# Value loads on another queue, plain outputs written in place, a read-back placed earlier, and small copies on another engine, in a fused attention, expert and MLP kernel

## The chip, the cores and the metric

The kernel runs on one core of one Trainium2 chip. The metric is the device time of one execution in microseconds (us), lower is better. The core has five engines with a queue each: TensorE (PE in the profile, PEld for its weight loads), VectorE (DVE), ScalarE (ACT), GpSimd (POOL) and SyncE (SP, which here only issues transfers). They order themselves by semaphores: an instruction's wait holds up all that stands behind it in the same queue.

## The reference

Three parts in a row, all in float32.

```
# attention: 4 batches, 8 heads, 576 positions, head size 64
scores = q @ k.T / 8
mask, heads 0..3 (plain):    0 <= i - j < 32
mask, heads 4..7 (dilated):  0 <= i - j < 128 and (i - j) % 4 == 0
x = softmax(scores + mask) @ v            -> (2304, 512)
# top-1 of 8 experts by cosine similarity; gate = the largest softmax weight
y[n] = gate[n] * (relu(x[n] @ w1[e]) @ w2[e])       # 512 -> 1024 -> 512
# MLP
h = y @ w_in;  out = (h * cos(h)) @ w_out           # 512 -> 2048 -> 512
```

## The kernel before

Attention takes the first 138 us of the span. A loop over the 4 batches holds 12 steps: 4 pairs of heads (p = 0 to 3, plain for p = 0 and 1, dilated for p = 2 and 3), 3 steps (u) for each pair. A step does two tiles of 96 queries for the two heads. The stages of step s are spread over the engines and lag each other:

- PE: mask and scores of step s (L600, L604); where s % 3 is 1, the transposes of the next pair's q (L588); the transposes of the probabilities of step s-1 (L613); probabilities times values of step s-2 (L625); where s % 3 is 1, the transposes of the next pair's k (L588 again). `transposes` first waits until all four loads of that pair, q and k of both heads, have landed (L581). `times_v` waits for the values of its pair where u is 0 (L623).
- DVE: row maximum (L1268) and subtraction (L1271) of step s; then `normalise(b, s - 2)`: denominator (L1291), reciprocal (L1293), product into `osb` (L1295); where s % 3 is 1, half of the k copies out of PSUM into `kT` (L334, called at L1261). A copy is there for each half of the positions and each head, four for a pair.
- ACT: where s % 3 is 1, the q copies (L937); exp of step s (L947); the copy of the transposed probabilities of step s-1 (L953); the other half of the k copies (L942); in steps 6 to 11 of batches 1 to 3 one square sum a step over rows of the previous batch, read from `xtok` (L960).
- POOL: for each pair, once `normalise` has done its third step, the store of `osb` into the DRAM tensor `x_rows`: one transfer (L525) for a plain pair, four (L529) for a dilated one.
- SP: all loads. The order for batch b is: q and k of pair 1; values of pair 0; q and k of pair 2; values of pair 1; q and k of pair 3; `load_rows(b)`; values of pair 2; q and k of the next batch's pair 0; values of pair 3.

`load_rows(b)` waits (L383) until all stores of batch b-1 have landed, and reads that batch's 576 complete rows of `x_rows` back into `xtok` (L386). The last store of batch b-1 can be issued only during step 1 of batch b, because the stages lag. The buffers for q, k, values and `osb` are double, with slot p % 2. Dilated values are loaded in 4 parts for each head (L378), plain ones in 3 (L369 to L373).

After the attention come the routing (L706 on), the expert blocks and the MLP, whose matmuls are on L763 to L765; they aren't touched by the change.

Of the kernel before, what the change touches and what calls it, by code (L numbers as in the profile page):

```python
# [5 lines left out]
ALU = mybir.AluOpType  # L6
# [7 lines left out]
P = 128  # L14
# [7 lines left out]
def fused_kernel(nc, q, k, v, emb, tau, w1, w2, w_in, w_out, out):  # L22
# [29 lines left out]
    STORES = 16 * 5  # L52
# [17 lines left out]
    with ExitStack() as ctx:  # L70
# [73 lines left out]
        def sb2(name, shape, dt=F32):  # L144
            return attention.enter_context(nc.sbuf_tensor(name, shape, dt))
# [9 lines left out]
        osb = [sb2(f"osb{i}", [QT, NT, 2, D]) for i in range(2)]  # L155
# [43 lines left out]
        v_in = [sem(f"v_in{i}") for i in range(2)]  # L199
        tr_done = sem_from("tr_done", 8)  # L200
        tr_out = [sem_from(f"tr_out{i}", 1) for i in range(2)]
        init_v = sem("init_v")
# [8 lines left out]
        inv_done = sem_from("inv_done", 2)  # L211
        norm_done = sem_from("norm_done", 4)
        stored = [sem(f"stored{i}") for i in range(2)]

# [108 lines left out]
        def half_out(copy, p, half, first=False):  # L323

            for h in range(2):
                rows = slice(h * D, (h + 1) * D)
                o = kT[p % 2][rows, h, WINDOW:WINDOW + S]
                i = bank[half + (4 if first else 0)][rows, 0:3 * QT]
                if p % PAIRS < PAIRS // 2:
                    o = o[:, half * 3 * QT:(half + 1) * 3 * QT]  # L330
                else:
                    o = o.rearrange("p (r i) -> p r i", r=DIL)[:, :, half * SEG // 2:(half + 1) * SEG // 2]
                    i = i.rearrange("p (i r) -> p r i", r=DIL)
                last = copy(o, i)  # L334
            last.then_inc(tr_out[half], 1)
# [14 lines left out]
        def _(sp):  # L350
# [9 lines left out]
            def load_v(b, p):  # L360

                slot = p % 2
                sp.wait_ge(pv_done, b * STEPS + 3 * p + 3)
                sp.sem_inc(carrier, 1)
                for h in range(2):
                    vb = v[bass.ds(b, 1), 2 * p + h]
                    if p < PAIRS // 2:

                        sp.dma_start(vw[slot][WINDOW:, 0, h, 0:D], vb[:, 0:QT].rearrange("o p d -> (o p) d")).then_inc(v_in[slot], 16)  # L369
                        later_tiles = vb[:, QT - WINDOW:QT - WINDOW + (NT - 1) * QT].rearrange("o (t p) d -> p (o t) d", p=QT)  # L370
                        sp.dma_start(vw[slot][0:QT, 1:NT, h, 0:D], later_tiles).then_inc(v_in[slot], 16)
                        late = vb[:, QT:NT * QT].rearrange("o (t p) d -> p (o t) d", p=QT)[QT - WINDOW:]
                        sp.dma_start(vw[slot][QT:P, 1:NT, h, 0:D], late).then_inc(v_in[slot], 16)  # L373
                    else:

                        vr = vb.rearrange("o (i a r) d -> r i (o a) d", a=2, r=2)
                        for t, j0, j1, r, i0 in V_PARTS:
                            sp.dma_start(vw[slot][j0:j1, t:t + 4:3, h, 0:D], vr[r, i0:i0 + j1 - j0]).then_inc(v_in[slot], 16)  # L378

            def load_rows(b):  # L380

                for s in range(2):
                    sp.wait_ge(stored[s], b * STORES)  # L383
                sp.sem_inc(carrier, 1)
                last = b - 1 if isinstance(b, int) else within(b - 1, B - 2, "under b > 0")
                sp.dma_start(xtok[:, bass.ds(last * NT, NT), :],  # L386
                             x_rows[bass.ds(last * S, S), :].rearrange("(t p) c -> p t c", p=QT)).then_inc(x_in, 16)
# [16 lines left out]
            with sp.Fori(0, B) as b:  # L404
                for p in range(PAIRS):
                    if p < PAIRS - 1:
                        load_qk(b, p + 1)
                    else:
                        with sp.If(b < B - 1):
                            load_qk(within(b, B - 2, "under b < B - 1"), PAIRS)  # L410
                    if p == 2:
                        before_this(sp, b, lambda: load_rows(b))
                    load_v(b, p)
                    if p == PAIRS - 1:
                        with sp.If(b > B - 2):
                            load_expert(0, 0, 0, 2)
# [30 lines left out]
        def _(pool):  # L447
# [68 lines left out]

            with pool.Fori(0, B) as b:
                for p in range(PAIRS):
                    slot = p % 2

                    pool.wait_ge(norm_done, b * STEPS + 3 * p + 7)
                    o = osb[slot][:].rearrange("p t h c -> p t (h c)")
                    xb = x_rows[bass.ds(b * S, S), 2 * p * D:2 * p * D + 2 * D]
                    if p < PAIRS // 2:
                        pool.dma_start(xb.rearrange("(t p) c -> p t c", p=QT), o).then_inc(stored[slot], 16)  # L525
                    else:
                        xr = xb.rearrange("(i a r) c -> r i a c", a=2, r=2)
                        for t, j0, j1, r, i0 in O_PARTS:
                            pool.dma_start(xr[r, i0:i0 + j1 - j0], o[j0:j1, t:t + 4:3, :]).then_inc(stored[slot], 16)  # L529
# [13 lines left out]

            pool.wait_ge(ids_ready, 1)
# [25 lines left out]
        def _(pe):  # L570
# [45 lines left out]
            def times_v(b, s):  # L616
# [302 lines left out]
        def _(act):  # L919
# [55 lines left out]
            with act.Fori(0, B) as b:  # L975
                for s in range(STEPS):
                    if s % 3 == 1:
                        next_pair(b, s, q_out)
                    exps(b, s)
# [6 lines left out]
                    if s in SQUARE_STEPS:  # L986
                        before_this(act, b, lambda: squares(b, SQUARE_STEPS.index(s)))
            probsT_out(B, -1)

# [225 lines left out]
        def _(dve):  # L1215
# [41 lines left out]
            def k_out(b, p, first=False):  # L1257
# [3 lines left out]
                half_out(cp, p, 1, first)  # L1261
# [12 lines left out]
            def normalise(b, s):  # L1274
# [6 lines left out]
                if u == 0:  # L1281

                    if p >= PAIRS // 2:
                        dve.wait_ge(stored[p % 2], b * STORES + 16)
                    else:
# [8 lines left out]
                dve.wait_ge(inv_done, G(3))  # L1294
                tt(osb[p % 2][:, 2 * u:2 * u + 2, :, :].rearrange("p t h c -> p (t h) c"), o[:, :, 0:D],  # L1295
                   inv[:, s % 2, :].unsqueeze(2).broadcast_to([QT, 4, D]), ALU.mult).then_inc(norm_done, 1)
# [385 lines left out]
```

## Time and profile before

| what | value |
| --- | --- |
| median of 3 runs (lowest, highest) | 855.46 us (854.33, 855.66) |
| profiled execution: its time, its span | 854.68 us, 852.8 us |
| PE busy | 823.2 us, 97% |
| DVE busy | 608.7 us, 71% |
| ACT busy | 489.9 us, 57% |
| POOL busy | 75.7 us, 9% |
| mean granted TensorE clock | 0.994 |

The span is the part of the time in which the engines work; 1.9 us of the profiled execution lie around it. Busy shares are averages over stages that differ: a stage is read from its own windows and its timeline. A matmul's shown duration is longer than the step to the next one, since they are pipelined, so what a group costs PE is read from start to start.

### The profile page before, as it was taken

The page shows a single profiled execution, that of the slowest core. Times are in us where ns is not written, and L with a number is a line of the kernel's source. Part 1 is how long each engine was busy: PE and PEld are TensorE (multiplying, and loading weights), DVE is VectorE, ACT ScalarE, POOL GpSimd, SP SyncE. Part 2 cuts the span into 40 slices and gives each one's busy share as a digit, 9 for nine tenths or more (in the row PEclk, how much of TensorE's full clock was granted, in tenths as well). Part 3 has the DMA queues.
Part 4 walks back from the last instruction along what each step waited for, and adds up shares of the span by engine and source line. Part 5 has one row for each costly group of instructions (what it writes and reads, how often), then busy time and mean ns, then how long its engine had stood idle before and what let it go on. Part 6 is the DMA issues. An engine that isn't in the chain of part 4 may idle for free.

```text
span 852.8 us, 15550 instructions
## 1 busy us (share of the span) xinstructions
PE 823.2 (97%) x5046; PEld 753.6 (88%) x5046; DVE 608.7 (71%) x1187; ACT 489.9 (57%) x948; POOL 75.7 (9%) x129
## 2 busy tenths in 40 slices
PE   7999999989999999999999999999999999999994
PEld 5778787879999999999989999989999998999993
DVE  7888887876555555555577777798777788777762
ACT  4567767644455454444466666676666676666652
POOL 3112112240100000000000000011000003000002
PEclk9999999999999999999999999999999999999998
DMA  7597886255535434434431211223121214122001
GB/s 148 121 223 180 192 192 197 64 151 170 185 124 162 148 123 125 148 128 144 124 100 52 73 63 62 73 89 111 51 75 50 75 49 149 55 70 67 9 1 74
DMA packets 114913, 93.79 MB, mean 110 GB/s; under 512 B 65816, under 2 KB 94488, under 8 KB 114848
## 3 DMA queue, kind: packets, MB, share of 16 engines
q1 hardware_dynamic: 109920, 78.81, 32.5%
q0 software_dynamic: 4928, 14.16, 5.0%
q8 instruction: 35, 0.57, 0.3%
q14 instruction: 30, 0.25, 0.1%
HBM read 83.51 MB, written 9.44 MB: 109 GB/s over the span
## 4 chain that ended last, share of the span: by engine, by line
PE 84%; DVE 6%; issue 3%; DMA 2%; ACT 2%; POOL 1%; another core or an unknown queue 0%; POOLq 0%; DVEq 0%; ACTq 0%; SPq 0%
PE bank L765 24%; PE bank L763 24%; PE bank L764 24%; PE bank L625 2%; PE bank L604 2%; DMA xtok<-x_rows 2%; PE bank L613 1%; PE bank L588 1%; DVE shifted L1271 1%; DVE row_max L1268 1%; PE bank L706 1%; ACT probs L947 1%; PE bank L805 1%; DMA x_rows<-osb 1%; DVE kT L334 1%
## 5 line engine op out<-in xcount | busy, mean ns | idle before, releaser
L763 PE MATMUL bank<-yh,up_l 128*128 128x384 f32 x384 | 129.4, 337 | 0.5 <-DVE yl L1619 0.5
L765 PE MATMUL bank<-yh,up_h 128*128 128x384 f32 x384 | 129.5, 337 | 0.0
L764 PE MATMUL bank<-yl,up_h 128*128 128x384 f32 x384 | 128.9, 336 | 0.0
L765 PE MATMUL bank<-dn_h,hid 128*128 128x512 f32 x288 | 113.9, 396 | 0.0
L763 PE MATMUL bank<-dn_h,hid 128*128 128x512 f32 x288 | 112.5, 391 | 1.4 <-DVE hid L1597 1.4
L764 PE MATMUL bank<-dn_l,hid 128*128 128x512 f32 x288 | 113.8, 395 | 0.0
L1344 DVE TENSOR_TENSOR dn_l<-dn_raw,dn_h 128x512 fp32r<-128x512 f32 (+1 forms) x79 | 71.8, 909 | 54.5 <-ACT dn_h L998 52.5
L1141 ACT ACTIVATE work<-bank 128x384 f32<-128x384 f32 x96 | 47.2, 492 | 79.7 <-PE bank L765 78.7
L998 ACT ACTIVATE dn_h<-dn_raw 128x512 fp32r<-128x512 f32 (+1 forms) x79 | 63.7, 806 | 41.8 <-PE bank L765 41.8
L1153 ACT ACTIVATE work<-work 128x384 f32<-128x384 f32 x96 | 50.5, 526 | 63.8 <-DVE work L1592 61.8
L763 PE MATMUL bank<-xh,up_l 128*128 128x352 f32 x256 | 83.9, 328 | 2.0 <-DVE XS L1479 1.0
L1587 DVE TENSOR_SCALAR work<-work 128x384 f32<-128x384 f32 x96 | 34.7, 362 | 70.7 <-ACT work L1141 70.2
L763 PE MATMUL bank<-hid,dn_l 128*128 128x352 f32 x256 | 82.8, 324 | 0.8 <-issue 0.8
L764 PE MATMUL bank<-hid,dn_h 128*128 128x352 f32 x256 | 82.9, 324 | 0.0
L765 PE MATMUL bank<-xh,up_h 128*128 128x352 f32 x256 | 82.6, 322 | 0.0
L765 PE MATMUL bank<-hid,dn_h 128*128 128x352 f32 x256 | 82.4, 322 | 0.0
L764 PE MATMUL bank<-xl,up_h 128*128 128x352 f32 x256 | 82.2, 321 | 0.0
L1344 DVE TENSOR_TENSOR up_l<-up_raw,up_h 128x512 fp32r<-128x512 f32 (+1 forms) x79 | 71.8, 909 | 8.0 <-ACT up_h L998 7.4
L763 PEld LDWEIGHTS bank<-yh,up_l 128*128 128x128 f32 x384 | 72.2, 188 | 5.2 <-issue 1.1
L1086 ACT ACTIVATE hid<-bank 128x352 fp32r<-128x352 f32 x64 | 29.5, 463 | 80.8 <-PE bank L765 80.4
L764 PEld LDWEIGHTS bank<-yl,up_h 128*128 128x128 f32 x384 | 72.1, 188 | 4.1
L765 PEld LDWEIGHTS bank<-yh,up_h 128*128 128x128 f32 x384 | 72.0, 188 | 0.0
(212 smaller groups left out, 1692.4 us busy)
## 6 DMA issues: line engine op xcount, KB each, us to landing
up_raw<-in_moe_w_dram SPq DMA_DIRECT2D x32, 512.0 KB, 3.6
dn_raw<-in_moe_w_dram SPq DMA_DIRECT2D x32, 512.0 KB, 3.6
up_raw<-in_moe_w_in_dram SPq DMA_DIRECT2D x24, 512.0 KB, 3.4
dn_raw<-in_moe_w_out_dram SPq DMA_DIRECT2D x24, 512.0 KB, 3.6
qn<-in_q_dram SPq DMA_DIRECT2D x32, 144.0 KB, 2.9
kn<-in_k_dram SPq DMA_DIRECT2D x32, 144.0 KB, 3.3
xtok<-x_rows SPq DMA_DIRECT2D x4, 1152.0 KB, 7.6
x_rows<-osb POOLq DMA_DIRECT2D x8, 288.0 KB, 3.5
```

The source lines that it names most:

```text
L334: last = copy(o, i)
L604: last = mm(o[:QT, i * 256:(i + 1) * 256].rearrange("p (h c) -> p h c", h=2), qT[p % 2][:, t * QT:(t + 1) * QT], kT[p % 2][:, :, t * QT:t ...
L625: last = mm(bank[6 + s % 2][:QT, i * VN:(i + 1) * VN], probsT[s % 2][:, i * QT:(i + 1) * QT], vw[p % 2][:, 2 * u + i // 2, i % 2, :], star ...
L763: mm(o, w[1], x[0], start=first, stop=False, skip_group_check=True)
L764: mm(o, w[0], x[1], start=False, stop=False, skip_group_check=True)
L765: return mm(o, w[0], x[0], start=False, stop=last, skip_group_check=True)
L998: A(hi[s][:, rows, :], raw[s][:, rows, :], ACT.Copy).then_inc(w[f"{which}_hi"], 1)
L1086: A(hid[:, f % 4, 0, 0:TB], bank[4 + f % 4][:, 0:TB], ACT.Relu).then_inc(ex_h_hi, 1)
L1141: A(turns, bank[6 + i % 2][:, 0:HR], ACT.Copy, scale=1 / (2 * PI), bias=ROUND).then_inc(turns_ready, 1)
L1153: A(folded, red2, ACT.Abs).then_inc(folded_ready, 1)
L1344: ins = tt(lo[s][:, rows, :], raw[s][:, rows, :], hi[s][:, rows, :], ALU.subtract)
L1587: ts(whole, turns, ROUND, None, ALU.subtract).then_inc(whole_ready, 1)
```

## The change

- Dilated values are loaded from POOL's queue, right behind the plain store of the pair two earlier, with semaphores of their own (`dil_v_in`). SP loads only plain values.
- `normalise` writes plain outputs straight into `xtok`, and their store reads `xtok`. `osb` serves the dilated pairs only, so that `STORES` counts 4 stores of a slot and batch where it counted 5.
- `load_rows(b)` reads back the dilated half of the columns only, and stands ahead of the loads of p = 1 in SP's queue where it stood ahead of the values of p = 2.
- The denominators go to ACT (`denominators`), and so does one of DVE's two k copies (`k_head` signals it).

```diff
-    STORES = 16 * 5
+    STORES = 16 * 4
-        def half_out(copy, p, half, first=False):
-            for h in range(2):
+        def half_out(copy, p, half, first=False, heads=(0, 1), signal=None):
+            for h in heads:
...
-            last.then_inc(tr_out[half], 1)
+            last.then_inc(signal or tr_out[half], 1)
...
-                sp.dma_start(xtok[:, bass.ds(last * NT, NT), :],
-                             x_rows[bass.ds(last * S, S), :].rearrange("(t p) c -> p t c", p=QT)).then_inc(x_in, 16)
+                sp.dma_start(xtok[:, bass.ds(last * NT, NT), DM // 2:],
+                             x_rows[bass.ds(last * S, S), DM // 2:].rearrange("(t p) c -> p t c", p=QT)).then_inc(x_in, 16)
...
                 for p in range(PAIRS):
+                    if p == 1:
+                        before_this(sp, b, lambda: load_rows(b))
                     if p < PAIRS - 1:
                         load_qk(b, p + 1)
...
-                    if p == 2:
-                        before_this(sp, b, lambda: load_rows(b))
-                    load_v(b, p)
+                    if p < PAIRS // 2:
+                        load_v(b, p)
...
+            def load_dilated_v(b, p):
+                slot = p % 2
+                pool.wait_ge(pv_done, b * STEPS + 3 * p + 3)
+                pool.sem_inc(carrier, 1)
+                for h in range(2):
+                    vr = v[bass.ds(b, 1), 2 * p + h].rearrange("o (i a r) d -> r i (o a) d", a=2, r=2)
+                    for t, j0, j1, r, i0 in V_PARTS:
+                        pool.dma_start(vw[slot][j0:j1, t:t + 4:3, h, 0:D], vr[r, i0:i0 + j1 - j0]).then_inc(dil_v_in[slot], 16)
...
                     if p < PAIRS // 2:
-                        pool.dma_start(xb.rearrange("(t p) c -> p t c", p=QT), o).then_inc(stored[slot], 16)
+                        pool.dma_start(xb.rearrange("(t p) c -> p t c", p=QT),
+                                       xtok[:, bass.ds(b * NT, NT), 2 * p * D:2 * (p + 1) * D]).then_inc(plain_stored, 16)
+                        load_dilated_v(b, p + PAIRS // 2)
...
+            pool.wait_ge(plain_stored, B * PAIRS // 2 * 16)
             pool.wait_ge(ids_ready, 1)
...
+                    pe.wait_ge(k_head, b * PAIRS + p + 1)
...
-                    pe.wait_ge(v_in[p % 2], b * (PLAIN_IN + DIL_IN) + (PLAIN_IN if p < 2 else PLAIN_IN + DIL_IN))
+                    pe.wait_ge(v_in[p % 2] if p < 2 else dil_v_in[p % 2], (b + 1) * (PLAIN_IN if p < 2 else DIL_IN))
...
+                act.wait_ge(tr_done, b * 4 * PAIRS + 4 * p + 12)
+                half_out(lambda o, x: A(o, x, ACT.Copy), p, 1, first, (0,), k_head)
+
+            def denominators(b, s):
+                act.wait_ge(pv_done, b * STEPS + (s + 7))
+                act.wait_ge(inv_done, b * STEPS + (s + 3))
+                s %= STEPS
+                A(denom[:, s % 2, :], bank[6 + s % 2][:QT, 0:4 * VN].rearrange("p (a c) -> p a c", a=4)[:, :, D],
+                  ACT.Copy, bias=1e-9).then_inc(denom_done, 1)
...
                         next_pair(b, s, q_out)
+                    if s >= 2:
+                        denominators(b, s - 2)
+                    else:
+                        before_this(act, b, lambda: denominators(b, s - 2))
                     exps(b, s)
...
-                half_out(cp, p, 1, first)
+                half_out(cp, p, 1, first, (1,))
...
-                dve.wait_ge(pv_done, G(7))
-                ts(denom[:, s % 2, :], o[:, :, D], 1e-9, None, ALU.add).then_inc(denom_done, 1)
                 dve.wait_ge(denom_done, G(3))
                 V.reciprocal(inv[:, s % 2, :], denom[:, s % 2, :]).then_inc(inv_done, 1)
```

## Rows read from the trace of the kernel before

**Rows 1.** Busy time in one pair's window: PE, PEld, DVE, ACT, POOL, clock, DMA.

```profile
72.03:79.87 7.84, 7.64 (x66) 6.32 (x64) 7.06 (x18) 5.82 (x14) 2.28 (x5) 1.00 0.92 209
```

**Rows 2.** PE's timeline, batches 1 to 3: start, duration, engine, line, operation.

```profile
52.43 0.66 PE L588 MATMUL bank<-ident,qn 96*128 96x96 f32 x6
...
83.45 1.03 PE L604 MATMUL bank<-kT,qT 128*96 128x256 f32 x4
84.32 0.66 PE L588 MATMUL bank<-ident,qn 96*128 96x96 f32 x6
...
86.52 1.03 PE L604 MATMUL bank<-kT,qT 128*96 128x256 f32 x4
...
88.37 0.38 PE L600 MATMUL bank<-mask,ident_bf 96*96 96x512 bf16 x1
...
89.82 0.55 PE L613 MATMUL bank<-ident,probs 96*128 96x96 f32 x4 [0.20 <-ACT probs L947]
...
95.81 0.82 PE L625 MATMUL bank<-vw,probsT 128*96 128x72 f32 x8
...
115.81 0.66 PE L588 MATMUL bank<-ident,qn 96*128 96x96 f32 x6
```

**Rows 3.** DVE's timeline, steps 4 and 5 of batch 2.

```profile
84.52 0.69 DVE L1268 TENSOR_REDUCE row_max<-bank 96x4 f32<-96x512 f32 x1 [0.26 <-PE bank L604]
...
86.75 0.91 DVE L334 COPY kT<-bank 64x288 f32<-64x288 f32 x2
87.69 0.69 DVE L1268 TENSOR_REDUCE row_max<-bank 96x4 f32<-96x512 f32 x1
```

**Rows 4.** ACT's timeline, step 4 of batch 2.

```profile
86.87 0.81 ACT L942 ACTIVATE kT<-bank 64x288 f32<-64x288 f32 x2
```

**Rows 5.** SP's timeline, batches 1 and 2: start, time to issue, what.

```profile
53.01 0.33 SPq L386 DMA_DIRECT2D xtok<-x_rows  x1
...
75.39 0.87 SPq L357 DMA_DIRECT2D qn<-in_q_dram  x2
76.36 1.01 SPq L357 DMA_DIRECT2D kn<-in_k_dram  x2
...
85.01 0.33 SPq L386 DMA_DIRECT2D xtok<-x_rows  x1
86.12 5.97 SPq L378 DMA_DIRECT2D vw<-in_v_dram  x8
```

**Rows 6.** POOL's timeline, steps 1 to 4 of batch 2.

```profile
79.71 2.58 POOL L529 DMA_DIRECT2D x_rows<-osb  x4 [5.25 <-DVE osb L1295]
87.54 0.76 POOL L525 DMA_DIRECT2D x_rows<-osb  x1 [5.25 <-DVE osb L1295]
```

**Rows 7.** Chain that ended last, one piece in batch 3: start, duration, what.

```profile
116.48 7.50 DMA xtok<-x_rows
```

**Rows 8.** Transfers by issue: count, KB each, median us to landing.

```profile
kn<-in_k_dram SPq DMA_DIRECT2D x32, 144.0 KB, 3.3
...
vw<-in_v_dram SPq DMA_DIRECT2D x32, 40.0 KB, 2.4
```

**Rows 9.** Line L378 alone (dilated values), those issued in 85 to 93.

```profile
DMA to landing us min/median/max: 3.7/5.3/6.4
```

**Rows 10.** Busy time by window, near the start and the end; columns as above.

```profile
8.00:10.00 2.00, 1.78 (x6) 1.25 (x7) 0.00 (x0) 0.38 (x2) 1.69 (x11) 0.72 1.10 193
10.00:12.00 2.00, 2.00 (x6) 1.23 (x6) 1.37 (x2) 0.45 (x1) 1.42 (x8) 0.50 0.53 118
12.00:14.00 2.00, 2.00 (x19) 1.82 (x18) 1.56 (x3) 1.22 (x4) 0.97 (x5) 0.93 0.83 186
...
844.00:846.00 2.00, 0.00 (x0) 0.00 (x0) 0.00 (x0) 0.00 (x0) 0.26 (x1) 0.79 0.45 170
```

**Rows 11.** Groups by shape in 20 to 190: count, busy us, mean ns, idle.

```profile
L953 ACT ACTIVATE probsT<-bank 128x384 f32<-128x384 f32 x46 | 21.9, 475 | 0.3
...
L1009 ACT ACTIVATE logT<-bank 16x192 f32<-16x192 f32 x12 | 3.8, 315 | 1.9 <-PE bank L681 1.2
```

More of the change, by code:

```diff
@@ L154, in fused_kernel @@
         probsT = [sb2(f"probsT{i}", [P, 4 * QT]) for i in range(2)]
-        osb = [sb2(f"osb{i}", [QT, NT, 2, D]) for i in range(2)]
+        osb = [sb2(f"osb{i}", [QT, NT, 2 * D]) for i in range(2)]
         row_max = sb2("row_max", [QT, 2, 4])
@@ L199, in fused_kernel @@
         v_in = [sem(f"v_in{i}") for i in range(2)]
+        dil_v_in = [sem(f"dil_v_in{i}") for i in range(2)]
         tr_done = sem_from("tr_done", 8)
         tr_out = [sem_from(f"tr_out{i}", 1) for i in range(2)]
+        k_head = sem("k_head")
         init_v = sem("init_v")
@@ L210, in fused_kernel @@
         denom_done = sem_from("denom_done", 2)
-        inv_done = sem_from("inv_done", 2)
+        inv_done = sem_from("inv_done", 4)
         norm_done = sem_from("norm_done", 4)
         stored = [sem(f"stored{i}") for i in range(2)]
+        plain_stored = sem("plain_stored")
         x_in = sem("x_in")
@@ L366, in load_v @@
                     vb = v[bass.ds(b, 1), 2 * p + h]
[L367 to L378, printed above, removed]
+                    sp.dma_start(vw[slot][WINDOW:, 0, h, 0:D], vb[:, 0:QT].rearrange("o p d -> (o p) d")).then_inc(v_in[slot], 16)
+                    later_tiles = vb[:, QT - WINDOW:QT - WINDOW + (NT - 1) * QT].rearrange("o (t p) d -> p (o t) d", p=QT)
+                    sp.dma_start(vw[slot][0:QT, 1:NT, h, 0:D], later_tiles).then_inc(v_in[slot], 16)
+                    late = vb[:, QT:NT * QT].rearrange("o (t p) d -> p (o t) d", p=QT)[QT - WINDOW:]
+                    sp.dma_start(vw[slot][QT:P, 1:NT, h, 0:D], late).then_inc(v_in[slot], 16)
             def load_rows(b):
@@ L521, in _ @@
                     pool.wait_ge(norm_done, b * STEPS + 3 * p + 7)
-                    o = osb[slot][:].rearrange("p t h c -> p t (h c)")
+                    o = osb[slot]
                     xb = x_rows[bass.ds(b * S, S), 2 * p * D:2 * p * D + 2 * D]
                     if p < PAIRS // 2:
-                        pool.dma_start(xb.rearrange("(t p) c -> p t c", p=QT), o).then_inc(stored[slot], 16)
+                        pool.dma_start(xb.rearrange("(t p) c -> p t c", p=QT),
+                                       xtok[:, bass.ds(b * NT, NT), 2 * p * D:2 * (p + 1) * D]).then_inc(plain_stored, 16)
+                        load_dilated_v(b, p + PAIRS // 2)
                     else:
@@ L987, in _ @@
                         before_this(act, b, lambda: squares(b, SQUARE_STEPS.index(s)))
+            denominators(B, -2)
             probsT_out(B, -1)
+            denominators(B, -1)
             def weights_hi(w, which, raw, hi, i, J, per, slots_free, parts=1, part=0):
@@ L1280, in normalise @@
                 o = bank[6 + s % 2][:QT, 0:4 * VN].rearrange("p (a c) -> p a c", a=4)
[L1281 to L1285, printed above, removed]
+                if p < PAIRS // 2:
+                    rows = xtok[:, bass.ds(b * NT + 2 * u, 2), 2 * p * D:2 * (p + 1) * D]
+                else:
+                    rows = osb[p % 2][:, 2 * u:2 * u + 2, :]
+                    if u == 0:
                         def slot_stored():
@@ L1289, in normalise @@
                         before_this(dve, b, slot_stored)
-                dve.wait_ge(pv_done, G(7))
-                ts(denom[:, s % 2, :], o[:, :, D], 1e-9, None, ALU.add).then_inc(denom_done, 1)
                 dve.wait_ge(denom_done, G(3))
                 V.reciprocal(inv[:, s % 2, :], denom[:, s % 2, :]).then_inc(inv_done, 1)
-                dve.wait_ge(inv_done, G(3))
-                tt(osb[p % 2][:, 2 * u:2 * u + 2, :, :].rearrange("p t h c -> p (t h) c"), o[:, :, 0:D],
-                   inv[:, s % 2, :].unsqueeze(2).broadcast_to([QT, 4, D]), ALU.mult).then_inc(norm_done, 1)
+                dve.wait_ge(inv_done, G(5))
+                tt(rows.rearrange("p t (h c) -> p t h c", h=2), o[:, :, 0:D].rearrange("p (t h) c -> p t h c", t=2),
+                   inv[:, s % 2, :].rearrange("p (t h) -> p t h", t=2).unsqueeze(3).broadcast_to([QT, 2, 2, D]), ALU.mult).then_inc(norm_done, 1)
             def over_e(x):
```

## The prediction

> **What bounds the kernel now.** I first looked at busy time by window, to find the stage that the change can touch. The attention takes 138 of the 852.8 us, and there a pair of heads takes 7.84 us, of which PE is busy 7.64, DVE 7.06, ACT 5.82 and POOL 2.28 [rows 1]. So PE sets the pace, DVE is close behind, and the other two have room. Then I read PE's timeline for its gaps. A pair has one: scores start at 86.52, and the transposes of their probabilities start only at 89.82, after 0.20 us idle [rows 2]. Between them lie the row maximum, the subtraction and the exp. The row maximum starts at 87.69, since DVE copies k until then [rows 3]. That gap is what a lighter DVE can shorten.
>
> Then I read the transfer queues, since the change reorders them. The loads come early enough today: for batch 2, SP issues q and k of pair 2 from 75.39 to 77.37 [rows 5], and PE transposes them at 84.32 [rows 2], some 4 us after the last of them landed (last issue at about 76.9, 3.3 us to landing [rows 8]: 80.2). The read-back is another matter. SP can issue it only when the stores of the batch before have landed. In batch 2 the last four are issued from 79.71 to 82.29 [rows 6], and the read-back goes out 2.7 us after that, at 85.01 [rows 5], about what a transfer takes to land [rows 8]. In batches 1 and 3 it goes at 53.01 [rows 5] and 116.48, and takes 7.5 us to land [rows 7]; ACT's first square sum of the batch comes close behind it.
>
> **The read-back's new place.** This edit decides the sum. `load_rows(b)` now stands ahead of `load_qk(b, 2)` and `load_v(b, 1)` in SP's queue. What it waits for is not earlier: the last four stores of batch b-1 still go out once step 11 is normalised, which happens in step 1 of batch b. Plain stores no longer count in that wait, but they were never the last. So SP stands at that wait until 53.01, 85.01 and 116.48 of the old time, and q and k of pair 2, which went out at 75.39, are now queued behind it.
>
> When do they land? From the read-back's issue to the next issue is 86.12 - 85.01 = 1.1 us [rows 5]. The four loads are issued over some 2.0 us, the last starting 1.55 us after the first [rows 5]. That one needs 3.3 us to land [rows 8]. Sum: 1.1 + 1.55 + 3.3 = 5.95 us after the read-back's issue, at 58.96, 90.96 and 122.43. PE wants them at 52.43, 84.32 and 115.81 [rows 2]. PE is in order, so the transposes of older probabilities and the products with values stand behind this wait and nothing covers it: 6.5 + 6.6 + 6.6 = 19.8 us. In addition the loads run behind the read-back's own data. Dilated values issued behind the full read-back took 5.3 us instead of 2.4 [rows 8, 9], 2.9 more. Half the bytes give half of that, and the last k load is 2.6 us behind it. I take 0.5 us for each batch, 1.5 in all; the bounds are 0 and 3 x 2.9 = 8.7.
>
> What is late next: SP issues the plain values of pair 1 behind k, from 88.2 on. At no more than the 0.75 us of a dilated issue (5.97 / 8 [rows 5]) the sixth starts at 92.0 and lands at 94.4. PE's product with them stands just ahead of the mask of step 6, which starts 4.05 us after the stalled transposes [rows 2]; so it is wanted some 3.4 us after PE resumes, at 94.4. A tie at the worst, and a lower clock would give it more room: 0.
>
> **The clock after the stall.** PE will stand idle for about 7 us, three times. At the end of the trace the granted clock falls from full (2.4 GHz) to half (1.2 GHz) in a window in which PE does nothing, 844 to 846 [rows 10]. At the start it is at half for (0.28 + 0.50 + 0.07) x 2 x 2 = 3.4 us with PE busy [rows 10]. Work that PE sets then takes twice the time, so each stall costs another 3.4 / 2 = 1.7 us, 5.1 in all; bounds 0 (no fall) and 3 x 3.4 = 10.2 (the stretch is twice as long).
> The Trainium skill (TensorE: Matmul & The Clock Gate, Part 1) says the throttled state is the default and activity lifts it; the rows agree, and by either the term stands.
>
> **The half read.** It lands in some 7.5 / 2 + 1 = 4.8 us instead of 7.5, and is wanted by step 6, which is now later by the stall. The square sums no longer wait. From PE's transposes in one batch to the next is 31.89 and 31.49 us [rows 2], against 4 x 7.84 = 31.36 for undisturbed pairs [rows 1]: 0.53 + 0.13 too much, and as I take it the same 0.13 behind batch 3's. Gain 0.8 us.
>
> **DVE's copies on ACT.** DVE loses 48 denominators and 16 copies of half its 0.91 us [rows 3], about 1 us for each pair. But PE's gap closes only as far as the exp chain lets it. A row maximum that waits for PE starts 84.52 - 83.45 = 1.07 us after its scores [rows 2, 3]; so the one at 87.69 could start at 86.52 + 1.07 = 87.59: 0.1 us a pair, 1.6 us for 16. ACT gains 3 denominators and a copy. A copy of 384 columns takes 475 ns, one of 192 takes 315 [rows 11]: 0.83 ns a column, so one of 4 columns takes 0.16 us by that line and at most 0.3. With 0.2 for each and 0.4 for the k copy, ACT goes from 5.8 to 6.8 us of 7.8 [rows 1]. It fits, but the k copies move: they ended at 86.87 + 0.81 = 87.68 [rows 4], now at 87.68 + 0.25 + 0.4 = 88.33, and PE's next scores want them at 88.37 [rows 2]. That is a tie. I take 0, with bounds of 0 and 0.3 x 16 = 5 us lost. On the other side the whole gap might go. From 88.37 PE issues a mask and scores, at most 0.38 + 0.87 us (0.87 from 83.45 to 84.32), and stands until 89.82 [rows 2]: 0.2 to 0.4 us a pair, up to 6 us gained.
>
> **Dilated values from POOL.** For batch 2 POOL's plain store ends at 88.30. Its issues take 2.58 / 4 = 0.65 us each for nearly the same shapes [rows 6]: the eighth starts at 92.8 and lands 2.4 to 3.4 us later [rows 8], 95.2 to 96.2. The product with them starts at 95.81 [rows 2]. So they come from 0.6 us early to 0.4 late, in each of 8 dilated pairs; I take 0.2 late, 1.6 us, with bounds 0 and, should an issue cost 0.76 as the large store's does, 8 x 1.3 = 10. SP is freed of 5.97 us of issues a pair, which gains nothing, since SP's queue is late only through its wait.
> The Trainium skill (DMA: Bandwidth & Descriptors, Issuing engines are not separate DMA queues) says that another issuing engine saves only sequencer time and the transfers share the same 16 engines; by it too this edit alone brings nothing. No row here has the same load from both queues.
>
> **Plain outputs in place.** The product writes as many elements, and the store moves the same 512 B pieces. `normalise` loses a wait on a store that had landed long before. I price both at 0. The read-back at the end of attention is issued at about 144 and isn't wanted until three quarters of the transposes of rows are through, near 153; halved, it stays hidden. The experts and the MLP are untouched.
>
> **The sum**, against the profiled execution's own 854.68 us, which is 0.8 below the median and inside the spread of the three runs: 854.68 + 19.8 + 1.5 + 5.1 - 0.8 - 1.6 + 0 + 1.6 = 880.3 us.
>
> **Rivals.** (a) The stall is there, but the clock holds, or the gaps close further than I think: 880.3 - 5.1 = 875.2, down to 869 if the exp gap goes too. For it: the rows don't show how long PE must idle for the clock to fall. Against: 7 us is a long gap, and it fell at the start of the trace with PE only lightly used. (b) POOL's values or ACT's k copies are late as well, each pair: 880.3 + 5 to 10, some 887. For it: both are ties on paper. Against: after each stall, and while the clock is low, both have slack. (c) Faster. SP's wait doesn't reach PE, because the last stores of the batch before land in time: they would have to land 6.6 us sooner, by 78 for batch 2, before they are even issued (79.71 [rows 6]). Then only the gains are left: 854.68 - 0.8 - 1.6 = 852.3, to 848 with the full gap. It takes a misreading of the queue's order on my part. (d) No change: a short stall of 1 us a batch against gains of 2.5; from the same numbers hardly possible.
>
> **Chances.** My forecast 0.70, 874 to 886; (a) 0.14; (b) 0.11; (c) 0.04; (d) 0.01. A measurement of this kernel can tell about 0.2%, 1.7 us. Faster 0.04, same 0.01, slower 0.95. The range 871 to 888 leaves out the ends of (a) and (b) and all of (c).
>
> **What the profile after would show.** Right: three idle stretches of PE of 6.5 to 7.5 us ahead of the transposes of q (L588) in step 4 of batches 1 to 3, released by the loads of q or k; in SP's timeline the read-back directly ahead of q and k of pair 2; a granted clock of about 0.5 for some 3 us behind each stretch; batch 0 with nothing of the kind; no wait of the square sums on `xtok`; row maxima that wait for PE, not for DVE. Each undisturbed pair at 7.7 to 7.85 us. Wrong: q and k of pair 2 landed before PE gets there, or stretches far off 7 us; PE waiting for `vw` over 0.5 us in each dilated pair; scores waiting for ACT's k copies; pairs below 7.5 us.

## The result and the profile after

The change makes the kernel slower: 886.88 us (median of 4 runs, 885.89 to 887.93) against 854.89 us (4 runs, 854.21 to 855.66) for the kernel before on the same chip. The ratio is 1.0389, with a 95% interval of 1.0368 to 1.0411. The forecast was 880.3 us, with 874 to 886 for its own mechanism: the sign was right, the loss was some 7 us larger than forecast, and the time lies above that range. The profiled execution took 887.93 us with a span of 886.4 us, where before's took 854.68 us with 852.8.

The page of the profile after, busy times and the two lines of the slices that matter:

```profile
PE 831.0 (94%) x5046; PEld 763.5 (86%) x5046; DVE 597.0 (67%) x1123; ACT 500.8 (56%) x1012; POOL 116.9 (13%) x193
...
PE   7969695898999999999998999999999999999994
...
PEclk9979797899999999999999999999999999999998
```

PE executes the same instructions, but its share falls from 97% to 94%. Three slices of the attention (the third, fifth and seventh) are less busy, and the clock line dips in the same three and once more in the eighth, where the attention ends. PE's timeline after shows what they are; L598 is the line that was L588:

```profile
45.83 0.66 PE L598 MATMUL bank<-ident,qn 96*128 96x96 f32 x6
...
61.50 1.22 PE L598 MATMUL bank<-ident,qn 96*128 96x96 f32 x6 [7.92 <-DMA kn<-in_k_dram]
...
71.52 0.66 PE L598 MATMUL bank<-ident,qn 96*128 96x96 f32 x6
...
79.11 0.66 PE L598 MATMUL bank<-ident,qn 96*128 96x96 f32 x6
...
86.69 0.66 PE L598 MATMUL bank<-ident,qn 96*128 96x96 f32 x6
...
102.31 1.22 PE L598 MATMUL bank<-ident,qn 96*128 96x96 f32 x6 [7.86 <-DMA kn<-in_k_dram]
...
144.85 1.22 PE L598 MATMUL bank<-ident,qn 96*128 96x96 f32 x6 [9.52 <-DMA kn<-in_k_dram]
...
158.64 0.90 PE L636 MATMUL bank<-vw,probsT 128*96 128x72 f32 x8 [0.91 <-DMA vw<-in_v_dram]
```

Each row of L598 marks a pair, so a pair is read from one to the next. In batches 1, 2 and 3 the transposes of pair 2's q wait 7.92, 7.86 and 9.52 us for a k load. Undisturbed pairs take 79.11 - 71.52 = 7.59 and 86.69 - 79.11 = 7.58 us, where before took 7.84 [rows 1]. The pair behind a stall takes 71.52 - 61.50 = 10.02 us, and in batches 2 and 3 10.10 and 9.32. Batch 0 has no such wait.

SP's timeline after, where the wait comes from (batch 2):

```profile
83.58 0.41 SPq L374 DMA_DIRECT2D vw<-in_v_dram  x1
94.46 0.33 SPq L382 DMA_DIRECT2D xtok<-x_rows  x1
95.05 0.87 SPq L360 DMA_DIRECT2D qn<-in_q_dram  x2
96.01 2.14 SPq L360 DMA_DIRECT2D kn<-in_k_dram  x2
98.38 0.77 SPq L370 DMA_DIRECT2D vw<-in_v_dram  x1
```

SP issues nothing for 10.5 us, then the read-back, then q and k directly behind it. Before, q and k went out 9.6 us ahead of the read-back [rows 5]. How long those two k loads took from issue to landing, after:

```profile
DMA to landing us min/median/max: 5.5/5.6/5.7
```

It was 3.3 us before [rows 8]. And POOL's timeline after, the stores that SP waits for (batch 2, then batch 3), with the values between them:

```profile
90.00 2.58 POOL L538 DMA_DIRECT2D x_rows<-osb  x4 [5.00 <-DVE osb L1320]
107.23 0.76 POOL L532 DMA_DIRECT2D x_rows<-xtok  x1 [14.64 <-DVE xtok L1320]
108.07 5.12 POOL L522 DMA_DIRECT2D vw<-in_v_dram  x8
...
130.89 1.19 POOL L538 DMA_DIRECT2D x_rows<-osb  x2 [5.00 <-DVE osb L1320]
133.75 1.27 POOL L538 DMA_DIRECT2D x_rows<-osb  x2 [1.67 <-issue]
```

In batch 3 the four stores are split by a pause of 1.67 us, in which POOL waited for nothing that the profile shows.

Busy time by window after: an undisturbed pair, then 2 us pieces inside and behind the stall of batch 1 (columns as in rows 1):

```profile
79.11:86.70 7.59, 7.59 (x65) 6.39 (x64) 6.27 (x13) 6.61 (x21) 3.99 (x7) 1.00 0.48 120
54.00:56.00 2.00, 0.00 (x0) 0.00 (x0) 0.98 (x2) 0.00 (x0) 0.00 (x0) 1.00 0.50 120
56.00:58.00 2.00, 0.00 (x0) 0.00 (x0) 0.00 (x0) 0.00 (x0) 0.00 (x0) 0.56 1.22 267
...
64.00:66.00 2.00, 2.00 (x12) 1.86 (x12) 0.97 (x3) 1.36 (x4) 0.00 (x0) 0.50 0.57 112
66.00:68.00 2.00, 2.00 (x17) 1.65 (x17) 0.84 (x3) 0.81 (x3) 1.50 (x3) 0.88 0.49 114
```

PE is busy for all 7.59 us of the undisturbed pair. With PE idle since about 53.6, the granted clock is still full in 54 to 56 and falls to half (1.2 GHz) in 56 to 58. PE resumes at 61.50, and the clock comes back only within 66 to 68, some 5 us later. In batch 3 it is back some 3.5 us after PE has resumed.

**Where the time went**, from the starts of L598 and of the first transposes of rows behind the attention. From one row of L598 to the next in a stalled pair: 61.50 - 45.83 = 15.67, then 15.62, then 17.27 us. Less 7.59 each, that is 25.8 us of stall. The pairs behind them took 10.02, 10.10 and 9.32 us, 6.7 too much. The values came late in two dilated pairs, 0.67 and 0.91 us: 1.6. Up to the first q transposes of the loop this execution lost 13.38 - 11.90 = 1.5 (six transposes there took 1.19 us where before they took 0.69), and the end of the attention about 1. Against that stand about 4 us for the shorter pairs and the square sums' wait. Sum: 25.8 + 6.7 + 1.6 + 1.5 + 1 - 4 = 32.6. The spans differ by 33.6; the rest lies behind the attention, where after's clock is at half once more (0.50 in 170 to 174; before's read 1.00 at its own end of the attention, 136 to 158).

The 1.5 us of the start are not the change's. Kernel e, which is after once more, reaches the same transposes at 10.70, and kernel b, whose start is before's, at 13.65: the start of one kernel can differ by 2.7 us from one execution to the next, which is as much as the runs of most kernels here are apart. The clock column doesn't show it. In after's start it reads 1.00 in 12 to 14, while the six transposes at 13.38 take 1.17 us, where they take 0.66 later:

```profile
12.00:14.00 2.00, 2.00 (x8) 1.41 (x7) 1.24 (x3) 0.63 (x1) 1.15 (x6) 1.00 0.84 188
```

### The profile page after: what moved, and what is told of

Same layout as the page of the kernel before. It is cut to its first block, busy times and chain, and to the rows that moved or that the text cites. A ratio compares the mean times of both kernels' runs of the same rounds, so it can differ in the third digit from the quotient of the medians.

```text
span 886.4 us, 15723 instructions
## 1 busy us (share of the span) xinstructions
PE 831.0 (94%) x5046; PEld 763.5 (86%) x5046; DVE 597.0 (67%) x1123; ACT 500.8 (56%) x1012; POOL 116.9 (13%) x193
## 4 chain that ended last, share of the span: by engine, by line
PE 83%; DMA 4%; DVE 4%; issue 4%; ACT 2%; POOL 1%; SPq 1%; POOLq 0%; DVEq 0%; ACTq 0%
PE bank L776 24%; PE bank L774 24%; PE bank L775 24%; PE bank L615 3%; PE bank L636 3%; DMA kn<-in_k_dram 2%; PE bank L598 2%; PE bank L624 1%; PE bank L717 1%; PE bank L816 1%; DMA vw<-in_v_dram 1%; PE bank L611 1%; DMA x_rows<-osb 1%; DVE row_max L1295 1%; DVE shifted L1298 1%
## 5 line engine op out<-in xcount | busy, mean ns | idle before, releaser
L573 POOL DMA_INDIRECT out_dram<-osb,id_now x18 | 19.8, 1098 | 561.7 <-ACT osb L1194 546.9
```

The costliest lines, as they stand in the source:

```text
L573: pool.indirect_dma_start(out=out, out_offset=bass.IndirectOffsetOnAxis(ap=id_now[:, 6 * m + c:6 * m + c + 1], axis=0), in_=osb2[:, c, :], ...
```

## The experiments

Each ratio is against the kernel before, run on the same chip in the same series. The kernel before had medians of 853.41 us for a to d (9 runs), 853.29 for e to h (25) and 853.18 for i to k (23).

### a. The read-back where it stood before

All of the change, but with `load_rows` back in its old place:

```diff
                 for p in range(PAIRS):
-                    if p == 1:
-                        before_this(sp, b, lambda: load_rows(b))
                     if p < PAIRS - 1:
                         load_qk(b, p + 1)
...
+                    if p == 2:
+                        before_this(sp, b, lambda: load_rows(b))
```

> The kernel after, with the read-back alone moved back behind q and k of pair 3 (its old place, p = 2); it still reads only the dilated half. Theory 1 (nearly all of the loss is SP's wait standing ahead of q and k of pair 2): the three idle stretches and the low clock behind them go, and some 32 to 35 us come back, 852 to 856 us. Theory 2 (POOL's value loads and the denominators in ACT's queue cost a good part too): stays above 860 us.

Measured: 858.10 us (6 runs), ratio 1.0049 (1.0027 to 1.0072). The waits for k are gone, and 886.88 - 858.10 = 28.8 of the 32 us with them. The time lies just above the 852 to 856 us expected of theory 1. But it is not faster than before, though its pairs take 7.58 to 7.59 us. One place in the trace of this kernel says why: SP's timeline, the landing of POOL's eight value issues of batch 3, and PE's wait for them:

```profile
118.42 0.42 SPq L391 DMA_DIRECT2D up_raw<-in_moe_w_dram  x1
```

```profile
DMA to landing us min/median/max: 5.9/6.2/6.8
```

```profile
130.08 1.11 PE L636 MATMUL bank<-vw,probsT 128*96 128x72 f32 x8 [3.63 <-DMA vw<-in_v_dram]
```

Four loads of expert weights, 512 KB each, used to stand in SP's queue behind the dilated values of batch 3 and went out at 131.46. With the values gone from that queue they go out at 118.42, while POOL is issuing the values (from 118.99), which then need 6.2 us instead of some 2.4 [rows 8]. The clock falls there as well. Kernel f tests this.

### b. The early read-back alone

The kernel before, with only `load_rows(b)` (full width) moved to p == 1, ahead of `load_qk`: the same two lines of diff in the other direction.

> The kernel before, with the read-back of all columns alone moved ahead of the loads of p = 1. Theory 1: three stalls of 8 to 10 us and about 2 us of low clock each, and a full read-back in front of the loads that costs 1 to 2 us more each than the half one: 854.9 + 3 x (9 + 2 + 1.5) = 892 us, at least 885. Theory 2: 870 us or less.

Measured: 890.09 us (4 runs), ratio 1.0424 (1.0400 to 1.0449). PE's timeline at the start and in batch 1, and the landing of batch 2's two k loads:

```profile
13.65 1.17 PE L588 MATMUL bank<-ident,qn 96*128 96x96 f32 x6
...
65.14 1.22 PE L588 MATMUL bank<-ident,qn 96*128 96x96 f32 x6 [10.35 <-DMA kn<-in_k_dram]
```

```profile
DMA to landing us min/median/max: 8.4/8.4/8.5
```

This edit alone costs 36.7 us, more than the whole change, as expected (at least 885 us). Behind the half read k takes 5.6 us to land, behind the full one 8.4.

### c. The wait early, the data late

After, but SP only waits for the stores at p == 1; the read-back itself is issued in its old place. This leaves the queueing and takes the read-back's data away from in front of q and k.

```diff
-                        before_this(sp, b, lambda: load_rows(b))
+                        before_this(sp, b, lambda: rows_stored(b))
...
+                    if p == 2:
+                        before_this(sp, b, lambda: load_rows(b))
```

> The kernel after; SP still waits for the stores in the new place, but issues the read-back itself only behind q and k of pair 3. It tells the wait in the queue from the read-back's data in front of the loads. If the data is why k took 5.6 us to land and 2.1 us to issue where 3.3 and 1.0 were expected: each stall is 2.5 to 3.5 us shorter, 877 to 880 us, k lands in about 3.3 us. If it isn't: 885 us or more, with k at 5 us or more.

Measured: 879.89 us (4 runs), ratio 1.0318 (1.0275 to 1.0361). That is inside the 877 to 880 us expected. PE's waits are 4.69, 4.63 and 6.36 us. PE's and SP's timelines of batch 2 and the landing of its k loads:

```profile
95.43 1.22 PE L604 MATMUL bank<-ident,qn 96*128 96x96 f32 x6 [4.63 <-DMA kn<-in_k_dram]
```

```profile
91.62 1.01 SPq L360 DMA_DIRECT2D kn<-in_k_dram  x2
```

```profile
DMA to landing us min/median/max: 3.2/3.2/3.2
```

Against after, each wait is 3.2 us shorter (7.92 - 4.69, 7.86 - 4.63, 9.52 - 6.36). That is the price of 576 KB in front of the loads, which the prediction put at 0.5. It has two parts in the rows: the landing goes from 5.6 to 3.2 us, and the issue of the two k loads from 2.14 to 1.01 us. In batch 3 the pause on POOL is there too, so the extra 1.7 us stays. The three waits make 9.6 us, and the spans of the two profiled executions differ by 9.0; the medians differ by 7.0, with four runs each that spread over 2 (after) and 7 us (c).

### d. PE kept busy through the stall

After, with 28 useless products of the identity with itself ahead of the late transposes in batches 1 to 3. They write a bank that is overwritten later, so nothing of the output changes.

```diff
+            def keep_warm(b):
+                for half in range(2):
+                    pe.wait_ge(tr_out[half], b * 2 * PAIRS + 5)
+                for _ in range(28):
+                    mm(bank[0][:, 0:P], ident[:], ident[:], start=True, stop=True, skip_group_check=True)
...
+                    if s == 4:
+                        before_this(pe, b, lambda: keep_warm(b))
```

> The kernel after, with 28 matmuls without use ahead of the stalled transposes in step 4 of batches 1 to 3, some 6.8 us of work, so that PE isn't idle while it waits. If the low clock behind each stall costs its own 2.1 us: 887 - 3 x 2.1 = 880.5 us and a full clock throughout the attention. If the clock costs nothing of its own: 887 us.

Measured: 883.19 us (4 runs), ratio 1.0359 (1.0333 to 1.0384). PE's timeline of batch 1 (it counts each product twice):

```profile
53.30 6.41 PE L644 MATMUL bank<-ident 128*128 128x128 f32 x56
61.20 0.72 PE L598 MATMUL bank<-ident,qn 96*128 96x96 f32 x6 [1.49 <-DMA kn<-in_k_dram]
...
68.85 0.66 PE L598 MATMUL bank<-ident,qn 96*128 96x96 f32 x6
```

The transposes of q start at the same time as in after (61.20 for 61.50), so the stall is what it was. The pair behind them takes 7.65 us instead of 10.02, and in batch 2 7.64 instead of 10.10: the loss of 2.4 us behind a stall is the clock's, and it goes when PE is kept busy. In batch 3 the products were too few for the longer stall:

```profile
139.47 1.05 PE L598 MATMUL bank<-ident,qn 96*128 96x96 f32 x6 [3.10 <-DMA kn<-in_k_dram]
...
148.74 0.66 PE L598 MATMUL bank<-ident,qn 96*128 96x96 f32 x6
```

```profile
140.00:142.00 2.00, 2.00 (x15) 2.00 (x14) 0.00 (x0) 0.82 (x2) 0.00 (x0) 0.50 0.81 185
```

PE stood for another 3.10 us, the clock fell to half, and the pair took 9.27 us, as in after (9.32). So the products took away 4.8 of the 6.7 us, and the full clock throughout the attention that was expected, with 880.5 us, is missed. The profiled executions differ by 887.93 - 881.5 = 6.4 us, but they are after's slowest run and d's fastest, and d's has no half clock behind the attention. The medians differ by 3.7 us; d's longer waits for values (1.00 and 1.48 us for 0.67 and 0.91) take 0.9 us of the gain.

### e. After once more

> The kernel after, unchanged, to stand beside the others on the same chip: 1.039 times the kernel before, some 886 us. If the kernel with the filling matmuls really gained only what the medians say, this ratio is 1.0389; if chips differ, it moves.

Measured: 887.72 us (4 runs), ratio 1.0409 (1.0390 to 1.0428), with waits of 7.78, 7.58 and 9.23 us. The result, the longer third wait and the pause of 1.67 us repeat. The start doesn't:

```profile
10.70 0.66 PE L598 MATMUL bank<-ident,qn 96*128 96x96 f32 x6
```

These are the transposes that after's execution reached at 13.38.

### f. The expert weights held back

Kernel a, with one wait ahead of the first expert weights:

```diff
                         with sp.If(b > B - 2):
+                            sp.wait_ge(dil_v_in[1], B * DIL_IN)
                             load_expert(0, 0, 0, 2)
```

> The kernel after with the read-back in its old place, and in batch 3 SP waits until the last dilated values have landed before it loads the first expert weights (2 MB, now issued 13 us earlier than before). Theory A (these 2 MB held up the values of batch 3: 3.6 us of PE idle and a low clock behind it): 4.5 to 5.5 us less than with the read-back moved alone, 0.998 to 1.000 of the kernel before. Theory B (POOL is a slow way to issue the values): PE still waits for values in batch 3, ratio 1.004.

Measured: 853.43 us (10 runs), ratio 1.0007 (0.9993 to 1.0021). The weights go out at 131.96. Of the wait of 3.63 us nothing is left, and in all of batch 3 PE waits 0.39 us for `vw`, in the last pair:

```profile
132.08 0.87 PE L637 MATMUL bank<-vw,probsT 128*96 128x72 f32 x8 [0.39 <-DMA vw<-in_v_dram]
```

Against a that is 4.7 us by the medians and 3.6 by the ratios; the wait itself was 3.63, and in a the clock fell behind it.

### g. And the tail's order

Kernel f, with ACT's last copy of probabilities ahead of the denominators that after puts in front of it:

```diff
-            denominators(B, -2)
             probsT_out(B, -1)
+            denominators(B, -2)
             denominators(B, -1)
```

> As the one before, and behind the loop ACT copies the last transposed probabilities ahead of the denominators of step 10, not behind them. The last product then needn't wait for the product before it and a small copy: 0.9 us less, 0.996 to 0.999 of the kernel before.

Measured: 851.42 us (10 runs), ratio 0.9983 (0.9967 to 0.9998). Its window of an undisturbed pair, and the landing of batch 3's values:

```profile
76.31:83.89 7.58, 7.58 (x64) 6.36 (x63) 6.22 (x14) 5.47 (x16) 2.25 (x4) 1.00 0.72 169
```

```profile
DMA to landing us min/median/max: 1.9/2.3/3.4
```

Two lines of after show what the order costs: ACT's timeline, and PE's, at the end of the attention.

```profile
168.62 0.17 ACT L962 ACTIVATE denom<-bank 96x4 f32<-96x4 f32 x1 [0.38 <-PE bank L636]
168.97 0.49 ACT L974 ACTIVATE probsT<-bank 128x384 f32<-128x384 f32 x1 [0.19 <-issue]
```

```profile
169.52 1.55 PE L636 MATMUL bank<-vw,probsT 128*96 128x72 f32 x8 [0.94 <-ACT probsT L974]
```

The copy waits behind a denominator whose product PE has only just done, and PE waits 0.94 us for the copy. The medians of f and g differ by 2.0 us, ratios by as much; with some 1 us of uncertainty in that difference, 0.9 and 2 can't be told apart.

### h. The values back on SP

After with the read-back in its old place, the dilated values issued by SP where it issued them before, and the tail's order of g. No hold is needed, since the values again stand ahead of the weights.

```diff
+                    if p >= PAIRS // 2:
+                        load_dilated_v(b, p)
...
-                        load_dilated_v(b, p + PAIRS // 2)
```

> The kernel after with the read-back in its old place, the dilated values issued by SP again (each pair in its old place in the queue), and the tail order of the run before; no holding of expert loads. If POOL's queue gains or costs nothing by itself once the expert loads are held: the same as the run before within 1 us, except for the values of batch 0 (1.25 us late from POOL), so 1 us less: 0.995 to 0.998 of before.

Measured: 851.22 us (10 runs), ratio 0.9987 (0.9970 to 1.0003). That is 0.2 us from g's median, where 1 us less was expected: which engine issues the values makes no difference that these runs can measure, once neither is in the other's way. The traces do show a small one. PE waits for no values here, and in g 1.44 us in batch 0 and 0.53 in batch 3.

### i. Only ACT's part, on the kernel before

Before, with the denominators and the one k copy on ACT and the tail's order of g; plain outputs still go through `osb`, and the read-back is full.

```diff
+                act.wait_ge(tr_done, b * 4 * PAIRS + 4 * p + 12)
+                half_out(lambda o, x: A(o, x, ACT.Copy), p, 1, first, (0,), k_head)
...
+                        denominators(b, s - 2)
...
-                half_out(cp, p, 1, first)
+                half_out(cp, p, 1, first, (1,))
...
-                dve.wait_ge(pv_done, G(7))
-                ts(denom[:, s % 2, :], o[:, :, D], 1e-9, None, ALU.add).then_inc(denom_done, 1)
```

> The kernel before, with DVE's denominators and one of its two k copies on ACT, and nothing else of the change (the last probabilities copied ahead of the last denominators). If this edit is where the whole gain of an undisturbed pair comes from: pairs of 7.59 us instead of 7.84, 0.25 x 16 = 4 us less, less what ACT's first k copy costs at the start, 0.995 to 0.997 of before. If the gain needs the freed SP queue or the plain outputs in place: pairs above 7.7 us, ratio 0.998 or more.

Measured: 854.78 us (12 runs), ratio 1.0025 (1.0007 to 1.0044), where 0.995 to 0.997 was expected. The pairs are short (7.59 us), but three of them are not. The list of waits and ACT's and PE's timelines of this kernel:

```profile
ACT sq_junk L972 <- DMA xtok<-x_rows: 4.6, 3, 1.8
...
PE bank L589 <- ACT qT L939: 3.5, 3, 1.4
```

```profile
60.90 0.63 ACT L972 ACTIVATE sq_junk<-xtok 96x512 f32 x1 [1.79 <-DMA xtok<-x_rows]
```

```profile
58.90 0.66 PE L589 MATMUL bank<-ident,qn 96*128 96x96 f32 x6
...
68.17 0.66 PE L589 MATMUL bank<-ident,qn 96*128 96x96 f32 x6
```

PE reaches step 6 sooner, while the full read-back lands as late as before. ACT stands at the first square sum for up to 1.79 us and with it everything behind it in its queue, and the pair takes 68.17 - 58.90 = 9.27 us. So the gain of the lighter DVE stays only together with the half read (which needs the plain outputs in place); h, which has all of them, has no wait of `sq_junk` for the read-back.

### j. The first pair's k copies

Kernel h, but in the very first pair DVE does both of its k copies, since PE waited 1.3 us for ACT's third copy there.

```diff
+                if not first:
                     act.wait_ge(tr_done, b * 4 * PAIRS + 4 * p + 12)
...
+                if first:
+                    half_out(cp, p, 1, first, (0,), k_head)
                 half_out(cp, p, 1, first, (1,))
```

> The kernel with values on SP, the old place of the read-back and the mended tail, and in the very first pair DVE does both k copies of its half, so that the first scores needn't wait for ACT's third copy (0.9 to 1.3 us in the traces). 0.5 to 1 us less than that kernel, 0.996 to 0.999 of before.

Measured: 851.34 us (12 runs), ratio 0.9990 (0.9975 to 1.0005). No difference to h that can be measured, and 0.5 to 1 us was expected. The trace of the kernel before says why:

```profile
8.22 0.41 PE L600 MATMUL bank<-mask,ident_bf 96*96 96x512 bf16 x1 [1.36 <-POOL expert_no L485]
```

PE waits 1.36 us at the same place there, for POOL, and 1.43 us for POOL in j. The first scores start at 8.49 in h and at 8.43 in j: without ACT's copy another wait ends last, almost as late.

### k. The denominators behind the exp

Kernel j, with one call moved on ACT:

```diff
+                    exps(b, s)
                     if s >= 2:
                         denominators(b, s - 2)
...
-                    exps(b, s)
```

> As the one before, with ACT's denominators behind the exp of the same step, not ahead of it. If the denominator's wait for the product holds the exp chain that closes PE's gap, pairs get shorter than 7.59 us and 1 to 2 us go; if not, the same within 0.2%.

Measured: 871.66 us (5 runs), ratio 1.0235 (1.0215 to 1.0256). DVE's timeline, the list of waits and the window of one pair:

```profile
80.40 0.17 DVE L1332 RECIPROCAL inv<-denom 96x4 f32<-96x4 f32 x1 [0.76 <-ACT denom L974]
```

```profile
PE bank L635 <- ACT probs L980: 9.6, 18, 1.4
...
PE bank L622 <- ACT kT L967: 2.8, 13, 0.3
```

```profile
73.89:82.61 8.72, 8.15 (x64) 6.55 (x63) 6.28 (x13) 6.48 (x20) 2.28 (x4) 1.00 0.80 190
```

I had expected a gain or none. DVE takes the reciprocal right behind its subtraction. With the denominator behind an exp on ACT it waits about 0.8 us in each step, is late with the next row maximum, and so the next exp is late too: a ring that costs 1.1 to 1.5 us in each undisturbed pair (8.72 to 9.09 us for 7.59). DVE and ACT are no busier than in an undisturbed pair of after (6.28 and 6.48 us here, 6.27 and 6.61 there), so this is not load but order.

## Why the prediction was right in its mechanism and wrong in its size

The step that failed is the term "I take 0.5 us for each batch, 1.5 in all", for the read-back's data in front of the loads of pair 2. It measured 3.2 us for each batch, 9.6 in all, above its own bound of 8.7. The other misses are smaller and partly cancel: against a forecast loss of 25.6 us and measured spans 33.6 apart, the data cost 8.1 more than forecast, the queue's own part (with the pause on POOL) 3.7 less, the clock 1.6 more, the gains were 1.6 larger, and 3.5 us of the start, the end of the attention and what lies behind it were not in the sum.

The measured time is also what rival (b) named, "some 887", but not by its mechanism: POOL's values were late in two pairs and ACT's k copies only in the very first one.

**The stall: right.** SP stands at the wait for the last stores and the loads of pair 2 stand behind it. Kernel a takes the stall away, b makes it alone. The signs of the mechanism are there: three waits ahead of q's transposes in step 4 of batches 1 to 3, none in batch 0, released by k, and no square sum that waits. The sizes named with them are not: the waits are 7.92, 7.86 and 9.52 us where 6.5 to 7.5 was said, the undisturbed pairs take 7.59 where 7.7 to 7.85 was said, and the half clock lasts up to 5 us where 3 was said.

**The term that was too small: the read-back's data in front of the loads.** I took "0.5 us for each batch, 1.5 in all", with a bound of 8.7. It measures 3.2 for each batch (c against after), 9.6 in all: beyond the bound. I scaled what dilated values lost behind a full read-back by bytes, and then discounted it for distance in time. Both were wrong. The values of before were issued 1.1 to 7.1 us behind the read-back [rows 5] and the rows gave their mean loss; q and k start 0.6 us behind it and take all of it. And only the landing was counted, not that the issue itself slows down (k's two from 1.01 to 2.14 us, 4.50 us behind the full read of b).

**The queue's own part: too large.** I took 6.5 + 6.6 + 6.6 = 19.8 us. Kernel c has it alone: 57.52 - 45.09 - 7.59 = 4.84 us in batch 1, 4.80 in batch 2, 6.52 in batch 3. The last stores landed 1.9 us after POOL's four issues (92.58 to 94.46) instead of the 2.7 that I read from before, and the next issue came 0.6 us behind the read-back instead of 1.1. Batch 3 has the pause of 1.67 us on POOL besides. So 3 x 4.8 + 3 x 3.2 + 1.7 = 25.7 us, where 21.3 was forecast for the two terms together.

**The clock: right, 6.7 us for 5.1.** I took the 3.4 us of the kernel's start at half clock as the length of the stretch. Behind a stall it lasts some 5 us (from 61.50 to 66.5, if 0.88 in 66 to 68 is a mean of half and full), half of which is 2.5, as in 10.02 - 7.59 = 2.4. Kernel d shows for batches 1 and 2 that this part is the clock's (4.8 us of it); for batch 3, where PE stood idle again, it is taken to be the same. The Trainium skill (TensorE: Matmul & The Clock Gate, Part 1) says that the throttled state is the default and that activity lifts it; d agrees, 10.02 us without the useless products and 7.65 with them.

**The lighter DVE: 0.25 us a pair for 0.1.** The gap in front of the probabilities' transposes closes wholly: 7.59 busy of 7.59. The row maximum alone, which I took as the limit, gives 0.1; the rest is what the prediction's other bound was ("the whole gap"). With the square sums' wait about 4 us gained where the sum had 2.4, which hides part of the stall's excess. ACT's extra copies reached PE once, at the very start, with 0.94 us there; but before, PE waited 1.36 us for POOL at that place, and kernel j shows no gain from taking the copy back. So it cost next to nothing, and the 1.5 us of the start are not its doing. ACT's copy of 4 columns takes 0.17 us (0.2 taken).

**Values from POOL: 1.6 us, as forecast, but not as forecast.** An issue takes 0.64 us (5.12 / 8), so the tie is right; yet they are late in two pairs (0.67 and 0.91 us), not 0.2 in each: the total agrees by luck. And in a, where the stall no longer holds SP back, a wait appears that the prediction did not see: the expert weights move 13 us forward in SP's queue and collide with POOL's values, some 4 us (a against f). I had written that freeing SP of 5.97 us of issues "gains nothing", and had not asked what it would trigger. The Trainium skill (DMA: Bandwidth & Descriptors, Issuing engines are not separate DMA queues) says that the transfers of all issuers share the same 16 engines. Kernels a and f agree: 6.2 us to landing and a wait of 3.63 us with the weights beside them, none at that place without. So do g and h, 851.42 and 851.22 us from either queue.

**The half read: right in sign.** The square sums of after wait for nothing. What it is worth shows in i: without it, the faster pairs are given back.

**The tail** was not in the sum. About 1 us of after, by the trace; between f and g 2 us, of which 0.94 is the wait that the order made.

**What stays open.** The pause of 1.67 us between the second and third of POOL's last four stores in batch 3. It is in all seven profiles in which POOL issues the dilated values (after, a, c to g), each time 1.67 us, and in none of the six in which SP does (before, b, h to k). So it comes with the issues on POOL; what POOL does in it, no row shows, and it was not tried further. It costs something only where SP's loads hang on that store.

**What a kernel can gain from the change.** Everything but the read-back's place, with the weights held back and the tail mended (g), is 0.17% faster than before (0.9983, 0.9967 to 0.9998); h and j are as fast within the measurement. The interval of g only just leaves out no change, and those of h and j don't. So the useful parts are worth some 2 us (1.9 by the medians), at the edge of what these runs can tell, and the read-back's place costs 28.8 us with them and 36.7 alone.

## What to carry to other kernels

A load may be moved ahead in a queue only as far as what it waits for allows: everything behind its wait becomes as late as the wait, and in one more respect than the order shows, since the loads then also run behind its bytes. When an engine is relieved of issues, look for what stands next in its queue and at what those transfers will now collide with. A small operation moved to an engine with room still has a place in that engine's order, and it must come before whatever its consumer is not waiting for.

## What the runs showed of the hardware that I had not expected

- Loads close behind a large one in the same queue are slow twice over. k's two loads (144 KB each, with q's two ahead of them) behind no read-back, 576 KB and 1152 KB landed in 3.2, 5.6 and 8.4 us, and issuing both took SP 1.01, 2.14 and 4.50 us.
- Eight value issues on POOL landed in a median of 2.3 us, and in 6.2 us with 2 MB of expert weights issued from SP at the same time.
- With PE idle from 53.6, the clock was full in 54 to 56 and at half by 58 to 60; it came back some 5 us after PE had resumed. 6.4 us of useless products in the gap kept it up in batches 1 and 2; in batch 3, with 3.10 us idle behind them, it read 0.50 in 140 to 142.
- Kernel e reached the first q transposes of the loop at 10.70 us and after, the same kernel, at 13.38, with six transposes at 1.17 us and a clock column that read 1.00.
- The pause of 1.67 us on POOL, described above.
